# Constant products during a fetch, last rows stored from another queue, rows turned and last products ordered by row tile

## What was changed

Four edits. SyncE, and not GpSimd, issues the stores of the last block's three row tiles, after its other loads of the dense part and ahead of the loads of expert 1's weights; they have semaphores of their own. The first gather has a semaphore for each row tile, and TensorE turns row tile by row tile as each lands. TensorE runs 38 products of a constant 128x128 matrix ahead of these transposes and 8 behind them, into a part of a bank that nobody reads. In the last expert the last nine groups of second products are ordered so that row tile 0 ends after four of them and row tile 1 after six.

```diff
+IDLE_GATHER, IDLE_SPLIT = 38, 8
...
+        def store_rows(eng, t, s):
+            eng.wait_ge(x2_copied, t * ST + s + 1)
+            eng.dma_start(x2_rows[t * BLK + s * P:t * BLK + (s + 1) * P, :], x2_out[:, s, :])\
+                .then_inc((x2_stored if t < NB - 1 else x2_ended)[s], 16)
...
                 if i in FIRST_LOADS:
                     load_expert(0, FIRST_LOADS.index(i))
+            for s in range(ST):
+                store_rows(sp, NB - 1, s)
             expert_turns(sp, turn)
...
+            def gather_first():
+                for s in range(ST):
+                    nc.gpsimd.indirect_dma_start(
+                        out=x_rows[:, 0, s, :], out_offset=None, in_=x2_rows[:, :],
+                        in_offset=bass.IndirectOffsetOnAxis(ap=tokens_of(0, s), axis=0))\
+                        .then_inc(first_rows_in[s], 16)
...
-            for t in range(NB):
-                store_rows(t)
+            for t in range(NB - 1):
+                for s in range(ST):
+                    store_rows(pool, t, s)
+            pool.wait_ge(perm_ready, 1)
             for s in range(ST):
-                pool.wait_ge(x2_stored[s], 16 * NB)
-            pool.wait_ge(perm_ready, 1)
-            gather(0, 0)
+                pool.wait_ge(x2_stored[s], 16 * (NB - 1))
+            for s in range(ST):
+                pool.wait_ge(x2_ended[s], 16)
+            gather_first()
...
-                    act.wait_ge(edown_done, e * (ET + ST - 1) + ET + s)
+                    act.wait_ge(edown_done, e * (ET + ST - 1) + (ET if more else ET - 2) + s)
...
+            def edown_rows(e, q, f, s):
+                if s == 0:
+                    pe.wait_ge(eg_lo_ready, e * ET + f + 1)
+                    if f % 4 == 0:
+                        pe.wait_ge(ew_lo_done, 4 * e + 3 + f // 4)
+                at = 2 * WCH + f * DM
+                rows = slice(s * P, (s + 1) * P)
+                return three_products(acc_banks[s][:, 0:DM],
+                                      [(g_hi[:, f % GB, rows], g_lo[:, f % GB, rows],
+                                        w_hi[:, q, at:at + DM], w_lo[:, q, at:at + DM])],
+                                      f == 0, f == ET - 1)
...
+            def turn_first_rows():
+
+                for s in range(ST):
+                    pe.wait_ge(first_rows_in[s], 16)
+                    for k in range(KT):
+                        last = nc.tensor.transpose(turn_row_banks[k][:, s * P:(s + 1) * P],
+                                                   x_rows[:, 0, s, k * P:(k + 1) * P], ident[:])
+                        if s == ST - 1:
+                            last.then_inc(ex_turned, 1)
...
-                        turn_rows(e + 1, 1 - q, f - 4, i + q)
-                for f in range(ET - LAG, ET):
-                    edown(e, q, f)
-
-            for k in range(KT):
-                turn_rows(0, 0, k, 0)
+                        turn_rows(e + 1, 1 - q, f - 4, i)
+                if more:
+                    for f in range(ET - LAG, ET):
+                        edown(e, q, f)
+                    return
+                for f, s in ((ET - 3, 0), (ET - 2, 0), (ET - 3, 1), (ET - 1, 0), (ET - 2, 1), (ET - 1, 1),
+                             (ET - 3, 2), (ET - 2, 2), (ET - 1, 2)):
+                    last = edown_rows(e, q, f, s)
+                    if f == ET - 1:
+                        last.then_inc(edown_done, 1)
+
+            def keep_clock(count):
+
+                for _ in range(count):
+                    nc.tensor.matmul(ps_h[1][:, BLK:BLK + P], causal[:], causal[:], start=True, stop=True)
+
+            keep_clock(IDLE_GATHER)
+            turn_first_rows()
+            keep_clock(IDLE_SPLIT)
             expert_turns(pe, turn)
```

More of the change, by code:

```diff
@@ L274, in gated_attention_two_mlps @@
         x2_stored = [sem(f"x2_stored{i}") for i in range(ST)]
+        x2_ended = [sem(f"x2_ended{i}") for i in range(ST)]
         y_rows_free = sem("y_rows_free")
@@ L300, in gated_attention_two_mlps @@
         x_rows_in = [sem(f"x_rows_in{i}") for i in range(2)]
+        first_rows_in = [sem(f"first_rows_in{i}") for i in range(ST)]
         ex_turned = sem("ex_turned")
@@ L709, in keep @@
                     .then_inc(g_stored[pair % PAIR_SLOTS], 16)
[L711 to L715, removed]
             def route_constants():
@@ L1588, in turn_rows @@
                     pe.wait_ge(x_rows_in[q], 16 * ST * (earlier_users + 1))
-                if isinstance(e, int) and e == 0 and k == 0:
-                    pe.wait_ge(perm_ready, 1)
                 reached(pe, ex_lo_ready, (e - 1) * KT + k + 1)
```

## What the kernel has to compute

```python
# attention: 4 batches, 8 heads, 768 steps, head size 48
state = f[:, :, t, :, None] * state + np.einsum('bhd,bhe->bhde', k[:, :, t], v[:, :, t])
y[:, :, t] = np.einsum('bhd,bhde->bhe', q[:, :, t], state)
# dense MLP, 3072 rows, 384 -> 2048 -> 384
h = x @ w_in
x = np.maximum(0.01 * h, h) @ w_out
# experts, 384 -> 1024 -> 384, routed greedily by x @ w_gate with cap 384
for e in range(E):
    mask = assigned == e
    h = np.maximum(x[mask] @ w1[e], 0.0)
    out[mask] = h @ w2[e]
```

## Baseline

| | before |
|---|---|
| median of 3 runs | 904.75 us (902.96 to 907.33) |
| profiled execution, its own time | 909.74 us |
| span of its profile | 908.0 us |
| PE busy | 846.5 us (93%) |
| ACT, DVE, POOL busy | 372.7, 491.6, 229.3 us |
| mean granted clock of TensorE | 0.97 |

### One profiled run, no edit

One profiled execution on the slowest core, in us unless ns is written; L12 is line 12 of the kernel. 1 busy time (PEld: TensorE's weight loads), 2 busy tenths in 40 slices (PEclk: granted clock), 3 DMA queues, 4 the chain that ended last, 5 costly groups with the idle time before them and its releaser, 6 DMA issues.

```text
span 908.0 us, 16643 instructions
## 1 busy us (share of the span) xinstructions
PE 846.5 (93%) x6297; PEld 750.3 (83%) x6297; DVE 491.6 (54%) x1270; ACT 372.7 (41%) x826; POOL 229.3 (25%) x229
## 2 busy tenths in 40 slices
PE   6879899999999999999999999999868999999994
PEld 4657687777777778888988898989868999999994
DVE  8266657665665664545778887888512222222120
ACT  5364455454445543443323333332223444444431
POOL 5810000000000000120000000000024777777741
PEclk9979999999999999999999999999887999999998
DMA  7743444443444423664444544434412455455510
GB/s 217 217 124 116 132 132 129 136 135 118 136 119 152 131 93 125 214 205 131 143 150 128 166 123 117 128 105 120 159 41 76 154 183 162 142 175 170 175 43 26
DMA packets 59735, 123.68 MB, mean 136 GB/s; under 512 B 8336, under 2 KB 37008, under 8 KB 59664
## 3 DMA queue, kind: packets, MB, share of 16 engines
q1 hardware_dynamic: 44496, 75.23, 29.1%
q0 software_dynamic: 10560, 42.48, 13.0%
q10 hardware_dynamic: 4608, 5.02, 2.0%
HBM read 83.37 MB, written 34.60 MB: 130 GB/s over the span
## 4 chain that ended last, share of the span: by engine, by line
PE 76%; DVE 11%; DMA 3%; ACTq 3%; ACT 3%; issue 3%; POOL 1%; SPq 0%; DVEq 0%; POOLq 0%
PE ps_h L1406 14%; PE ps_h L1407 11%; PE ps_h L1408 11%; PE ps_heads L1351 4%; PE ps_heads L1406 3%; PE ps_heads L1408 3%; PE ps_heads L1407 3%; ACTq L856 3%; PE ps_u L1406 2%; PE ps_gate L1455 2%; DVE g_lo L1098 2%; PE ps_gate L1406 2%; PE ps_u L1408 2%; PE ps_u L1407 2%; PE ps_gate L1408 2%
## 5 line engine op out<-in xcount | busy, mean ns | idle before, releaser
L1406 PE MATMUL ps_h<-x_hi,w_hi 128*128 128x384 f32 x576 | 207.9, 361 | 12.0 <-DVE x_lo L1073 10.5
L1407 PE MATMUL ps_h<-x_lo,w_hi 128*128 128x384 f32 x576 | 195.4, 339 | 0.0
L1408 PE MATMUL ps_h<-x_hi,w_lo 128*128 128x384 f32 x576 | 195.4, 339 | 0.0
L1406 PEld LDWEIGHTS ps_h<-x_hi,w_hi 128*128 128x128 f32 x576 | 109.7, 190 | 45.1 <-issue 27.1
L1078 DVE TENSOR_TENSOR w_raw<-ps_h,w_raw 128x384 f32<-128x384 f32 x128 | 71.1, 556 | 122.6 <-ACT w_raw L875 122.2
L904 ACT ACTIVATE g_hi<-qk 128x384 fp32r<-128x384 f32 x128 | 67.1, 525 | 169.1 <-PE ps_h L1408 91.2
L707 POOL DMA_DIRECT2D g_kept<-w_raw x64 | 34.7, 542 | 334.7 <-DVE w_raw L1078 334.7
L1407 PEld LDWEIGHTS ps_h<-x_lo,w_hi 128*128 128x128 f32 x576 | 110.0, 191 | 0.0
L875 ACT ACTIVATE w_raw<-ps_h 128x384 f32<-128x384 f32 x128 | 62.3, 487 | 116.0 <-PE ps_h L1408 115.8
L1408 PEld LDWEIGHTS ps_h<-x_hi,w_lo 128*128 128x128 f32 x576 | 109.8, 191 | 0.0
L759 POOL TENSOR_TENSOR w_lo<-w_raw,w_hi 128x1536 fp32r<-128x1536 f32 x28 | 97.9, 3510 | 41.0 <-ACT w_hi L948 40.9
(11 more groups left out here) (209 smaller groups left out, 1680.4 us busy)
## 6 DMA issues: line engine op xcount, KB each, us to landing
g_kept<-w_raw POOLq DMA_DIRECT2D x64, 384.0 KB, 2.9
qk<-g_kept SPq DMA_DIRECT2D x64, 384.0 KB, 3.3
w_raw<-w SPq DMA_DIRECT2D x32, 768.0 KB, 4.6
qk<-qkf SPq DMA_DIRECT2D x64, 144.0 KB, 2.9
vals<-v SPq DMA_DIRECT2D x32, 144.0 KB, 3.8
x_rows<-cum_rel POOLq DMA_DIRECT2D x24, 192.0 KB, 4.3
qk<-qkf SPq DMA_DIRECT2D x60, 72.0 KB, 2.2
xT<-y_pair ACTq DMA_DIRECT2D x48, 72.0 KB, 3.4
```

The source lines that it names most:

```text
L1406: nc.tensor.matmul(to, a_hi, b_hi, start=start, stop=False)
L1407: nc.tensor.matmul(to, a_hi, b_lo, start=False, stop=False)
L1408: last = nc.tensor.matmul(to, a_lo, b_hi, start=False, stop=stop)
```

## On the chip

The edit saved 0.66% of the run time.

| | before | after |
|---|---|---|
| median of 5 runs | 904.83 us (902.96 to 907.33) | 898.55 us (897.88 to 900.83) |
| profiled execution, its own time | 909.74 us | 898.55 us |
| span of its profile | 908.0 us | 896.8 us |
| PE busy | 846.5 us (93%) | 851.1 us (95%) |
| mean granted clock | 0.97 | 0.982 |

The ratio of after to before is 0.9934, with a 95% interval of 0.9909 to 0.9958: 0.4 to 0.9% faster, some 6 us.

The account below looks back on a forecast made before the run. TensorE was taken as over 90% busy, idling some ten microseconds between dense part and experts and at the end behind the scatters; 2.0 + 2.7 + 1.4 = 6.1 us saved gave 899.0 us, range 896.0 to 903.5.

Parts of the forecast that it names:

- The clock: Expert 0's first products: 18 take 0.32 us apart instead of 0.17; a clock that stays up saves about 2.7 us.
- That 38 products fit before the rows land: During the fetch: 38 constant products take about 8.1 us, from 672.9 to 681.0, just before the last landing near 681.8.
- The forecast's other price: Constant products at the opening's rate: 38 take 14.6 us, transposes start near 687.5, kernel ends near 907 us.
- The latency of store, fetch and turning: Between dense part and expert 0's first products: earlier last landing plus quicker turning and split, 2.0 us in the sum.
- turning and clock together: After the last landing: only three transposes remain, at full clock the split is done about 2.6 us later; 0.8 us gained.
- the store: Last row tiles' stores issued by SyncE instead of GpSimd: last landing about 1.2 us forward, to near 681.8.
- the point that the forecast raised and then left out of its sum: At the fetch: expert 1's first two weight loads queue behind the last stores, may slow gathers by half to one microsecond.
- The tail: End of kernel: row tile 0 done three groups (1.56 us) sooner, so the third scatter goes about 1.4 us earlier.

## Review

### Why the prediction was right, and where its terms were off

The forecast was 899.0 us, 6.1 us less than before by its sum; the median is 898.55 us, against 904.83 before. The main cause of the gain is that TensorE's clock stays up through the fetch. Before, TensorE stood still for 10 us while the last rows were stored and fetched, the granted clock went to 0.50 (1.2 GHz), and expert 0 began at 0.54: 22 matmul records in its first 7 us. The end of the wait and the transposes, before the change:

```profile
683.05 0.90 PE L1594 MATMUL ps_heads<-ident,xT 128*128 128x128 f32 x3 [9.96 <-DMA xT<-x_rows,perm]
```

```profile
683.00:686.00 3.00, 2.18 (x9) 1.78 (x9) 1.32 (x3) 1.47 (x3) 1.41 (x2) 0.50 0.56 159
```

With the constant products it is 1.00 (2.4 GHz) and 40 records. Read from ScalarE's last copy of x2 (the end of the dense part) to the end, in one profile of each kernel: taking only the products out of the changed kernel made it 2.83 us longer (232.01 against 229.18), and adding only them to the kernel before made it 3.41 us shorter (231.46 against 234.87). The whole change makes it 5.69 us shorter.

**The clock, forecast at 2.7 us behind the first product: right, 2.72 us.** The forecast took the low stretch before (18 products 0.32 us apart and not 0.17). The Trainium skill's page "TensorE: Matmul & The Clock Gate", section "What's actually happening", says that the throttled state is the default and activity releases it. The traces agree: 0.50 after the idle time, 1.00 throughout with the products. In the same section the page says that the hardware's view of activity runs free of the program, so that the moment of a change shifts from run to run. That fits the traces, in which the idle time alone does not say when the clock falls: it fell about 2.3 us after TensorE stopped in the kernel before, about 4.1 us after it in the changed kernel without products, and about 1.5 us after it in the one with no products behind the transposes.

**That 38 products fit before the rows land: right, but the margin was luck as far as the forecast knew.** It had 8.1 us, worked out from four records in the opening of the program, and 0.8 us to spare before the last landing. They took 8.64 us and ended about 1.2 us before the last landing, 0.2 us before TensorE started on the first rows. The forecast's other price, 24 records in 4.61 us as in the opening, which would have put the end near 907 us, did not occur here: 24 records at the measured rate (8.64 us for 76) take 2.7 us. Why the opening is slower was not tested.

**The latency of store, fetch and turning, forecast at 2.0 us: the term that was mis-sized, 1.22 us.** It splits, by kernels that differ in one thing on this stretch: 0.67 us is the full clock under the nine transposes (13.36 to 12.69 us from the last copy to expert 0's first product, with products alone), 0.28 us is turning by row tile (12.69 to 12.41), and 0.27 us is the store's move (12.41 with the stores put back to GpSimd, 12.14 with SyncE's). The forecast had 0.8 us for turning and clock together, where 0.95 came, and 1.2 us for the store, as the time by which the last rows land sooner. They land only 0.27 us sooner (9.61 us after the copy starts, against 9.88). The store itself gives most of what was forecast: the first gather is issued 0.94 us sooner after the copy (3.27 against 4.21 us). What took it back is the point that the forecast raised and then left out of its sum: 1.5 MB of expert 1's weights now come behind the stores and meet the gathers, whose landing took 5.3, 4.5 and 3.7 us instead of 3.1. With those loads held back until the gathers had landed, the gathers took 3.0 to 3.2 us and the first product came 0.64 us sooner. The Trainium skill's page "DMA: Bandwidth & Descriptors", section "Queues, rings and completion order", says that each DMA engine takes turns between the queues that have work for it. The traces agree, in that gathers on one queue slow while loads run on another, and do not when they are held back.

**The tail, forecast at 1.4 us: right, 1.48 us.** Before, the last scatter left 2.27 us after its copy began, held by two scatters of 1.28 us each ahead of it; now 0.76 us after. The stretch from expert 1's first transposes to the last scatter is 197.00 or 197.01 us in the six kernels with the new order of the last products and 198.48 and 198.52 in the two with the old.

**The sum.** 6.1 us forecast, 5.69 in the traces. Of these, 0.27 us were in no term: they lie behind the last scatter's issue and come and go with the engine that issues the last stores (9.24 to 9.27 us with GpSimd, 8.97 to 9.00 with SyncE), for a reason that is not shown. The terms themselves give 5.42. The medians differ by 6.3 us, with an interval that is 4 us wide, so that the median came within 0.5 us of the forecast is partly luck.

### What to carry to other kernels

Where the matmul engine must wait some microseconds in a program that it otherwise fills, read the granted clock of the stretch behind the wait as well as the wait: here a 10 us wait cost 2.7 us more after it had ended. Products that nobody reads, in number just enough to end as the data lands, gave that back, and the short waits that follow wanted filling too: with 16 in place of 38 the first product came 0.96 us later, and with none behind the transposes the stretch after it took 1.34 us more. The changed kernel has the same loss once more, some 30 us ahead of the third copy, where TensorE waits for VectorE and then starts at half the clock:

```profile
637.17 0.69 PE L1420 MATMUL ps_heads<-w_hi,g_hi 128*128 128x384 f32 x1 [3.79 <-DVE g_lo L1112]
```

```profile
637.00:642.00 5.00, 4.83 (x15) 4.83 (x16) 2.08 (x5) 1.48 (x4) 0.29 (x1) 0.50 0.51 157
```

Fifteen products start 0.32 us apart there and not 0.17, an estimated 2.2 us; filling that wait was not tried.

When a transfer is moved to another queue, look at what stands behind it in that queue: the loads that were let out behind the stores took two thirds of what the quicker store had gained.

### What was not expected of the hardware

- The idle time that the clock outlasts varies from kernel to kernel, in one profile of each. Without products behind the transposes it fell some 1.5 us into a gap of 1.97 us that follows only a few short ones; in the changed kernel without any products it was still 1.00 four microseconds after TensorE had stopped, at 671.97 us:

```profile
675.00:676.00 1.00, 0.00 (x0) 0.00 (x0) 0.00 (x0) 0.00 (x0) 0.74 (x1) 1.00 0.90 266
676.00:677.00 1.00, 0.00 (x0) 0.00 (x0) 0.00 (x0) 0.00 (x0) 0.69 (x2) 0.56 1.03 336
```

- The way back varies too. With no products behind the transposes the clock was back 3.0 us after the first product (685.82 to 688.8 us). Without any products it took from 680.7, when the transposes began, to about 689.8 us. With 16 products ahead of the gap and 8 behind, it was back about 3.8 us after TensorE resumed (677.74 to about 681.6 us), before any real product. These kernels differ in more than one thing, so which products did it is not shown.
- The start of the third copy lies between 667.18 and 673.29 us in the eight profiles. The first product behind the wait for VectorE some 30 us earlier, which comes before any edit acts, is spread as widely: 636.48 to 642.86 us. Such a spread is as large as the whole gain (twelve runs of the changed kernel without products took 897.31 to 905.76 us), and a change of this size is better read from a point in the trace that lies just ahead of it.
